# Weight scales between the high and low rounds of the third search phase

## The diff under test

The scales are made inside the third phase (number 2), after its six high rounds and the four short operations behind them, rather than ahead of it. TensorE's product that sums the norms moves with them, behind the sixth high round. The high rounds of that phase carry no splits any more. Of the 64 splits this phase takes six (five low rounds and the last comparison), and the four later phases take 14, 15, 14 and 15. Those beyond the twelve comparisons of a phase stand ahead of the wait for the totals.

```diff
-        SCALED_AFTER = 2
+        SCALED_IN = 2
@@ TensorE
-            def phase(i):
+            def phase(i, middle=None):
                 for r in range(ROUNDS):
+                    if r == HIGH_ROUNDS and middle:
+                        middle()
                     cross(i, r, J)
...
+            def sum_norms():
+                pe.wait_ge(weights.scanned, weights.scans)
+                nc.tensor.matmul(pss[:, :, :], ones_p[:, :], weights.sums[:, :, :], start=True, stop=True).then_inc(summed, 1)
+
             for i in range(E - 1):
-                if i == SCALED_AFTER:
-                    pe.wait_ge(weights.scanned, weights.scans)
-                    nc.tensor.matmul(pss[:, :, :], ones_p[:, :], weights.sums[:, :, :], start=True, stop=True).then_inc(summed, 1)
-                phase(i)
+                phase(i, sum_norms if i == SCALED_IN else None)
@@ VectorE
-            def phase(i, halves=()):
+            def phase(i, halves=(), middle=None):
...
-                    for h in islice(halves, 1):
+                    for h in islice(halves, 1 if middle is None or r >= HIGH_ROUNDS else 0):
                         split(h)
...
                 step(V.memset(base[0][:, :], 1.0))
+                if middle:
+                    middle()
                 search(HIGH_ROUNDS, LOW_ROUNDS)
...
-            with dve.Fori(0, SCALED_AFTER) as i:
+            with dve.Fori(0, SCALED_IN) as i:
                 phase(i)
-            scale_weights()
-            PER_PHASE = -(-8 * E // (E - 1 - SCALED_AFTER))
-            for n in range(E - 1 - SCALED_AFTER):
-                phase(SCALED_AFTER + n, range(PER_PHASE * n, min(PER_PHASE * (n + 1), 8 * E)))
+            EARLY = LOW_ROUNDS + 1
+            phase(SCALED_IN, range(EARLY), scale_weights)
+            LATER = E - 2 - SCALED_IN
+            ends = [EARLY + (8 * E - EARLY) * n // LATER for n in range(LATER + 1)]
+            for n in range(LATER):
+                phase(SCALED_IN + 1 + n, range(ends[n], ends[n + 1]))
             dve.wait_ge(weights.low_done, 8 * E)
```

## The program it belongs to

```python
def _attn_ref(x, filt_r, filt_i):            # x [4, 2496, 256]
    X = np.fft.rfft(x, axis=1)
    Y = X * (filt_r + 1j * filt_i)[None, :, :]
    return np.fft.irfft(Y, n=x.shape[1], axis=1).astype(np.float32)

def _moe_ref(x, w_gate, w1, w2):             # w1 [8, 256, 1024], w2 [8, 1024, 256]
    cap = N // E
    flat = (x @ w_gate).flatten()
    for idx in np.argsort(-flat):
        tok, e = (int(idx) // E, int(idx) % E)
        if assigned[tok] >= 0 or counts[e] >= cap:
            continue
        assigned[tok] = e
        counts[e] += 1
    for e in range(E):
        mask = assigned == e
        out[mask] = np.maximum(x[mask] @ w1[e], 0.0) @ w2[e]

def _moe2_ref(x, expert_emb, tau, w1, w2):   # each token to its nearest expert, weighted by the softmax
    for e in range(E):
        mask = expert_idx == e
        out[mask] = gate_w[mask, None] * (np.maximum(x[mask] @ w1[e], 0.0) @ w2[e])

def reference(**kwargs):
    return _moe2_ref(x=_moe_ref(x=_attn_ref(...).reshape(N, D), ...), ...)
```

## The kernel as it stood

| what | value |
|---|---|
| median of 3 runs | 1819.13 us (1815.18 to 1820.79) |
| profiled execution | 1819.71 us, its span 1817.9 us |
| granted TensorE clock, mean | 0.837 |
| PE busy | 1422.2 us (78%) |
| DVE busy | 1078.9 us (59%) |
| ACT busy | 665.5 us (37%) |
| POOL busy | 351.0 us (19%) |
| last scan instruction of ScalarE | starts at 451.2 us |
| TensorE's sum of the norms | starts at 451.4 us |
| phases 2 to 6 | 453.5 to 727.4 us |

### Profiler output for the unedited kernel

One profiled execution on the slowest core, in us unless ns is written; L12 is line 12 of the kernel. 1 busy time (PEld: TensorE's weight loads), 2 busy tenths in 40 slices (PEclk: granted clock), 3 DMA queues, 4 the chain that ended last, 5 costly groups with the idle time before them and its releaser, 6 DMA issues. The chain is left out here.

```text
span 1817.9 us, 35558 instructions
## 1 busy us (share of the span) xinstructions
PE 1422.2 (78%) x11224; PEld 1154.2 (63%) x11225; DVE 1078.9 (59%) x2889; ACT 665.5 (37%) x1025; POOL 351.0 (19%) x438
## 2 busy tenths in 40 slices
PE   4588899432433345669999999998499999999996
PEld 1233467322322234658888888887399999999996
DVE  1134343563777777956666777777665566666563
ACT  2122222354110110014555555555344444444442
POOL 2000000000000010023444444442122222222222
PEclk8689899555555555569999999999799999999998
DMA  8877556787222240021111232232211111111110
GB/s 218 254 228 222 188 182 210 279 292 274 81 92 75 88 141 24 0 75 30 47 48 48 90 88 89 89 92 86 86 52 48 48 48 49 43 49 49 44 41 4
DMA packets 95387, 190.39 MB, mean 105 GB/s; under 512 B 10719, under 2 KB 55718, under 8 KB 95071
## 3 DMA queue, kind: packets, MB, share of 16 engines
q1 hardware_dynamic: 78684, 143.24, 24.9%
q0 software_dynamic: 16624, 46.09, 7.6%
HBM read 135.37 MB, written 56.28 MB: 105 GB/s over the span
## 5 line engine op out<-in xcount | busy, mean ns | idle before, releaser
L1404 PE MATMUL two_psy<-down_high,two_hT 128*128 x1472 | 360.1, 273 | 1.2 <-DVE two_hT L1548 1.2
L1387 PE MATMUL two_psh<-two_xT,up_high 128*128 128x256 f16 x1472 | 358.7, 273 | 0.9 <-DVE two_xT L1557 0.9
L1404 PE MATMUL one_psy<-down_high,one_hT 128*128 (+1 forms) x1280 | 317.2, 276 | 0.6 <-DVE one_hT L1548 0.6
L1387 PE MATMUL one_psh<-one_xT,up_high 128*128 128x256 f16 x1280 | 315.9, 275 | 0.8 <-DVE one_xT L1557 0.8
L1387 PE MATMUL two_psh<-two_xT,up_low 128*128 128x256 f16 x736 | 201.2, 273 | 0.0
L1404 PE MATMUL two_psy<-down_low,two_hT 128*128 x736 | 200.6, 273 | 0.0
L1404 PE MATMUL one_psy<-down_low,one_hT 128*128 (+1 forms) x640 | 176.6, 276 | 0.0
L1387 PE MATMUL one_psh<-one_xT,up_low 128*128 128x256 f16 x640 | 176.1, 275 | 0.0
L753 PE MATMUL greedy_psx<-fixed_reached,greedy_best_open 128*88 128x77 bf16 (+1 forms) x672 | 67.6, 272 | 128.6 <-DVE fixed_reached L816 128.6
L1548 DVE TENSOR_TENSOR two_hT<-two_hid,two_hT 128x1024 f16<-128x1024 f32 x92 | 112.4, 1221 | 83.3 <-ACT two_hT L1454 83.3
L1453 ACT ACTIVATE two_hid<-two_psh 128x1024 f32<-128x1024 f32 x92 | 93.2, 1013 | 173.9 <-PE two_psh L1387 173.9
(11 more groups left out here) (307 smaller groups left out, 2585.7 us busy)
## 6 DMA issues: line engine op xcount, KB each, us to landing
stage<-in_moe_w SPq DMA_DIRECT2D x64, 1024.0 KB, 5.4
two_xg<-x_scratch SPq DMA_DIRECT2D x46, 265.0 KB, 2.8
spec_zr<-z_scratch SPq DMA_DIRECT2D x40, 256.0 KB, 6.7
u_scratch<-spec_ur SPq DMA_DIRECT2D x40, 256.0 KB, 5.7
z_scratch<-spec_go SPq DMA_DIRECT2D x42, 240.0 KB
spec_come<-u_scratch SPq DMA_DIRECT2D x42, 240.0 KB
spec_come<-in_x SPq DMA_DIRECT2D x42, 234.0 KB
y_scratch<-spec_go SPq DMA_DIRECT2D x42, 234.0 KB
```

The source lines that it names most:

```text
L1387: last = nc.tensor.matmul(psh[:, j, :], weights.up[a][:, bass.ds(e, 1), k * F + j * P:k * F + (j + 1) * P].rearrange("p o f -> p (o f)"), ...
L1404: last = nc.tensor.matmul(psy[:, q, 0:W], hT[s][:, a, j, q * P:(q + 1) * P], weights.down[b][:, bass.ds(e, 1), j, 0:W], start=(j == 0 and ...
```

## Measured

Run time went down by 1.0%.

| | before | after |
|---|---|---|
| median | 1819.96 us (4 runs, 1815.18 to 1824.2) | 1799.72 us (4 runs, 1798.51 to 1804.24) |
| ratio, 95% interval | | 0.9896 [0.9875, 0.9917] |
| profiled execution, its span | 1819.71 us, 1817.9 us | 1804.24 us, 1802.4 us |
| granted TensorE clock, mean | 0.837 | 0.838 |

The kernel became faster, by 20.2 us (1.0%) between these medians; the forecast was 1804 us from 1819.1 us. The profiled spans lie 15.5 us apart.

The account below looks back on a forecast made before the run. The search was taken as bound by VectorE's one dependent chain through seven phases. Terms -20.0 + 4.5 + 0.4 = -15.1 us turn 1819.1 into 1804 us, range 1798 to 1810 us.

Parts of the forecast that it names:

- The wait vanishes entirely: Head of phase three: VectorE's 20.0 us idle goes entirely, as it reaches the scales at about 460.5 us, after the norms.
- Making the scales stays on the chain, 1.4 us: Third phase, before the first low round: making the scales still costs VectorE's dependent chain 1.4 us.
- The first split waits about 0.4 us for ScalarE's high part: Third phase, first split: its loads have landed but the scale is new, so it may wait, adding about 0.4 us.
- Six splits stand open, 4.5 us: Four later phases, taking 14, 15, 14 and 15 splits: six of 0.74 us have no wait to hide in, costing 4.5 us.
- The sum, -15.1 us: Whole kernel: -20.0 us for the wait, +4.5 for open splits, +0.4 for the first split's wait.
- The expert passes stay the same: Behind the search: the expert passes start earlier and are otherwise the same, so 1819.1 becomes 1804 us.
- The feared loss of clock: TensorE-bound expert passes: two more 45 us slices at 0.7 speed would give about 1828 us; chance of slower 0.02.

## Review

### Why the prediction was right, and which terms were off

The cause of the gain is the removal of the idle time of VectorE at the head of the third phase, 19.99 us in the trace of the kernel before, in which it waited for ScalarE's scan of the weights and TensorE's sum of the norms. In the changed kernel the same engine works through the six high rounds in that time and finds the norms ready. That this wait is the whole gain of the search was shown from the other side: with the old order kept and only the scan cut short, so that it ended before phase two did, the search shortened by 19.8 us (295.3 to 275.5) and the kernel took 1800.81 us against 1817.84 (17.0 us less, with an interval from 11 to 20 us), while the splits stayed where they were.

**The wait vanishes entirely.** It was forecast that VectorE reaches the scales after about 28.4 us of work, later than the norms are summed. It reached them 28.5 us after the phase began (429.76 to 458.27 us), and the scan had ended at 450.45 us. Right.

**Making the scales stays on the chain, 1.4 us.** From the first operation on the norms to the first low round 1.35 us passed (458.27 to 459.62 us). Right.

**The first split waits about 0.4 us for ScalarE's high part.** A split is one of the 64 VectorE operations that make the low halves of the weights. The first one waited 0.46 us, as forecast, but this is not what the chain paid, as the forecast took it. Its round became 0.20 us longer (3.60 us against 3.40), because the rest ran where VectorE would have waited for TensorE anyway; with no split at all in the third phase this phase took 56.33 us in place of 56.53, again 0.20 us less. The phase without its long wait grew by 0.52 us (56.01 to 56.53): the other part is mostly an idle time of 0.29 us at its first operation, which the long wait had covered and the forecast did not have. In the kernel before with a shorter scan 0.21 us stand idle at the same place, right behind the second phase. That 0.4 came near 0.52 us is luck in part. The forecast also took nothing for the splits that leave the high rounds. That held: with only the distribution of the splits changed, and the scales where they were, the phase without its wait took 55.98 us against 56.01, so a split behind a comparison, where VectorE waits for TensorE, is free.

**Six splits stand open, 4.5 us.** A split stands open where VectorE has no wait left that it could fill. The number of these was right and their price too high. It was taken as 0.74 us each, the length of one split in the trace (six of these are 4.4 us, which the forecast carried as 4.5). The four later phases grew by 3.56 us in the changed kernel and by 3.6 us where only the distribution was changed, so 0.6 us for each. Some 0.2 us of this are not the splits' own: in the sixth phase two short operations behind them became longer, and why was not tested. Two reasons show in the traces. The first split beyond the thirteenth of a phase costs 0.53 us, as the wait for the totals, 0.70 us long when no split fills it, still hides a part. The further ones cost 0.66 and 0.70 us, as the lengths of neighbours overlap: four in a row take 2.73 us, which is 0.66 us for each behind the first, where one alone is shown 0.74 to 0.75 us long. The Trainium skill, in "Vector Engine (DVE) Microarchitecture Reference", section "5.2 Measured stream behaviour on trn2", gives back-to-back instructions 1.0417 ns per column and about 75 ns each, measured on streams of 32-bit integers; as an estimate from that page 512 columns would cost 608 ns. The trace agrees in so far as one more split costs less than the length shown for one alone, but it has 660 ns, and the measurement decides.

**The sum, -15.1 us.** The search shortened by 15.9 us. The difference of 0.8 us is the price of the splits that nothing covers (0.9 us less), with 0.1 us more in the third phase.

**The expert passes stay the same.** Nothing speaks against it, within the scatter of the profiles. What follows the search took 1090.8 us before and 1093.8 us in the first profile after, 1089.2 us in another profile of the same changed kernel. The feared loss of clock, two more slices of 45 us at 0.7 of full speed, did not come: the mean granted clock was 0.837 before and 0.838 and 0.843 after. The slice in which the passes begin, from about 772 us, has 0.6 before and 0.7 in both profiles after, and behind it each of the three has one slice of 0.7. The price put on such a slice, 11 to 13 us, is not shown either: in the one of before (1272 to 1318 us) TensorE was busy for only 20.0 of 45.5 us, and nearly all of the rest, 24.9 us, it waited for VectorE. The page of the changed kernel (part 2, the granted clock in tenths in 40 slices):

```profile
PEclk8689999555555555579999999999799999999998
```

The time came out at 1799.72 us in four runs, 20.2 us under before, which looks like 4 to 5 us more than the search gave. With six runs after and 17 before the medians were 1801.88 and 1817.84 us, 16.0 us apart, with a 95% interval of the ratio from 0.9894 to 0.9935. All 10 and 21 runs together give 17.8 us between medians and 16.6 us between means. So most of the excess was the scatter of few runs, and one or two us outside the search are not excluded: the part ahead of the third phase varied by 6.2 us between two profiles with the scales at the old place, the part behind the search by 4.6 us between two profiles of the same changed kernel. Why those parts scatter was not tested.

### What to carry to other kernels

A step that needs only a late result of another engine need not stand at a natural boundary of the code: look for the idle time in front of it, add up the work behind it that does not need the result, and put the step at the first place by which the result is surely there. Work that was meant to fill small waits in the meantime has to go elsewhere; count the waits left on the other side, as each piece without one is paid for (3.6 us of 20.0 here). A wait of such a piece is not yet a cost either: of 0.46 us here only 0.20 us reached the chain. Price such pieces by how much a phase grows with one more, not by the length of one instruction.

When the total moves by more than its parts explain, measure oftener before looking for a cause, and compare the stretch that was changed between the same two operations in each trace.

### What was not expected of the hardware

A wait between engines takes in the scatter of what precedes it. With only the distribution of splits changed, phase two ended at 425.60 us against 431.83 us before, and the norms were there at 447.50 us against 452.08 us: 6.2 us of earlier arrival became 4.6 us of earlier release and 1.7 us of longer wait. A single trace's wait is thus uncertain by one or two microseconds, while the phases themselves repeat to 0.1 us between executions (55.27, 55.30 and 55.30 us for one with 14 splits).
